# Attention and two mixture stages on one core: which engine copies which transposed bank, and in which order

## What was changed

In the attention, the two banks swap their engines: VectorE copies `t_ps[1]` and ScalarE copies `t_ps[0]`. ScalarE copies the third bank (`next_kq`) before `t_ps[0]`, not after. The copy of the left-over queries' blocks (`copy_rest`, slots 0 to 2) moves from ScalarE to VectorE, behind the copy of `t_ps[1]`. TensorE waits for the copy of `t_ps[0]` only after the lower halves of the third bank's transposes, ahead of the first lower half of `t_ps[0]`; without a third bank in the slot both waits are still at the start. At the end of the kernel the waits for the scatters move from GpSimd's queue to that of SyncE.

```diff
@@ turn_phase (TensorE)
                 if i > 0:
-                    pe.wait_ge(t_out[0], i)
                     pe.wait_ge(t_out[1], i)
...
                     else:
+                        if n == count and i > 0:
+                            pe.wait_ge(t_out[0], i)
                         low_half = tile_half(n - count, 0)
@@ VectorE
             def copy_turned(i):
 
-                dve.wait_ge(t_done[0], i + 1)
+                dve.wait_ge(t_done[1], i + 1)
                 if i > 1:
                     dve.wait_ge(pv_done, i - 1)
-                nc.vector.tensor_copy(pt[i % 2][:, 0, :], t_ps[0][:]).then_inc(t_out[0], 1)
+                nc.vector.tensor_copy(pt[i % 2][:, 1, :], t_ps[1][:]).then_inc(t_out[1], 1)
+
+            def copy_rest(at, s):
+
+                first = rest_blocks * rest_slots.index(s)
+                dve.wait_ge(rest_done, len(rest_slots) * (at - 1) + rest_slots.index(s) + 1)
+                if at > 1 and first == 0:
+                    dve.wait_ge(pv_rest_done, at - 1)
+                nc.vector.tensor_copy(pt_rest[:, first:first + rest_blocks, :].rearrange("p j n -> p (j n)"),
+                                      third_ps[:, 0:rest_blocks * P]).then_inc(rest_out, 1)
...
                     if i is not None:
                         copy_turned(i)
+                    if has_rest(at, s):
+                        copy_rest(at, s)
                     if has_kq(at, s - 1) and kq_piece(at, s - 1) == Q:
                         low_queries(at + 1)
@@ ScalarE (its copy_rest is removed)
             def copy_turned(i):
 
-                act.wait_ge(t_done[1], i + 1)
+                act.wait_ge(t_done[0], i + 1)
                 if i > 1:
                     act.wait_ge(pv_done, i - 1)
-                nc.scalar.copy(pt[i % 2][:, 1, :], t_ps[1][:]).then_inc(t_out[1], 1)
+                nc.scalar.copy(pt[i % 2][:, 0, :], t_ps[0][:]).then_inc(t_out[0], 1)
...
+                    if has_kq(at, s):
+                        next_kq(at, s)
                     if i is not None:
                         copy_turned(i)
                     if at == pairs and s == 1:
                         normalise_end()
-                    if has_kq(at, s):
-                        next_kq(at, s)
-                    if has_rest(at, s):
-                        copy_rest(at, s)
@@ the end: SyncE's queue, and GpSimd's
+            for par in range(2):
+                sp.wait_ge(y_scattered[par], 16 * len(range(par, slot_tiles, 2)))
...
-            for par in range(2):
-                pool.wait_ge(y_scattered[par], 16 * len(range(par, slot_tiles, 2)))
```

## The computation

```python
def _attn_ref(q, k, v):                       # 4 batches, 8 heads, seq 1152, head_dim 64
    q_pool = q.reshape(B, H, S // 2, 2, D).mean(axis=3)          # 576 queries
    scores = scale * np.matmul(q_pool, k.transpose(0, 1, 3, 2))  # 576 x 1152
    scores = scores - np.max(scores, axis=-1, keepdims=True)
    attn = np.exp(scores)
    attn = attn / (np.sum(attn, axis=-1, keepdims=True) + 1e-09)
    return np.matmul(attn, v)

def reference(**kwargs):
    attn_out = _attn_ref(**attn_kwargs)
    x = attn_out.transpose(0, 2, 1, 3).reshape(B * S, H * D)     # 2304 tokens x 512
    x = _moe_ref(x=x, **moe_kwargs)       # x @ w_in, softmax-gated, layer norm, @ w_out
    return _moe2_ref(x=x, **moe2_kwargs)  # top-1 routing to 8 experts, relu(x @ w1) @ w2
```

## Baseline

| What | Value |
| --- | --- |
| Median of three runs | 1019.0 us |
| The profiled execution's own time | 1019.42 us |
| Its span | 1017.2 us |
| TensorE busy | 983.4 us (97%) |
| VectorE busy | 697.3 us (69%) |
| ScalarE busy | 604.5 us (59%) |
| GpSimd busy | 450.2 us (44%) |
| Window 250.00 to 278.50 us, about one pair: TensorE busy | 27.64 of 28.50 us |
| The same window: VectorE, ScalarE, GpSimd busy | 23.48, 22.65, 22.19 us |
| Granted clock of TensorE in that window | 1.00 of full speed |

### One profiled run, no edit

How to read it: one execution, slowest core, us unless ns; L and a number is a source line. 1 busy time by engine, 2 the same in 40 slices (tenths; PEclk the granted TensorE clock), 3 DMA queues, 4 the chain that set the end, 5 groups by cost and what they waited for, 6 DMA issues and landing times.

```text
span 1017.2 us, 24648 instructions
## 1 busy us (share of the span) xinstructions
PE 983.4 (97%) x8598; PEld 725.9 (71%) x8598; DVE 697.3 (69%) x1543; ACT 604.5 (59%) x1358; POOL 450.2 (44%) x525
## 2 busy tenths in 40 slices
PE   8899999999999999999999999989999999999996
PEld 6666666666666666556888888877888888888885
DVE  5788888888888888956699998988856314133111
ACT  5788888888888888754754434363766434244221
POOL 4777777887777777662221221161112111111101
PEclk9899999999999999999999999998999999999999
DMA  5534444444444435223200000054766615111100
GB/s 143 129 96 111 109 105 105 110 106 99 113 113 112 101 97 158 47 84 90 98 22 22 32 22 21 22 196 149 270 237 206 243 43 175 66 42 34 43 22 2
DMA packets 102321, 101.59 MB, mean 100 GB/s; under 512 B 50926, under 2 KB 71406, under 8 KB 102064
## 3 DMA queue, kind: packets, MB, share of 16 engines
q1 hardware_dynamic: 96976, 88.07, 29.8%
q0 software_dynamic: 4000, 11.28, 3.4%
q10 hardware_dynamic: 1216, 0.59, 0.2%
HBM read 74.73 MB, written 11.27 MB: 85 GB/s over the span
## 4 chain that ended last, share of the span: by engine, by line
PE 51%; DVE 1%; DMA 0%; issue 0%; ACT 0%; POOL 0%; DVEq 0%; POOLq 0%
PE wide_ps L976 10%; PE wide_ps L978 10%; PE wide_ps L977 10%; PE o_ps L978 6%; PE o_ps L976 6%; PE o_ps L977 5%; PE t_ps L1457 2%; PE t_ps L1340 2%; PE wide_ps L1415 1%; DMA x_in<-token_rows,source_rows 0%; PE wide_ps L1475 0%; DVE x_lo L1731 0%; DVE token_pick L1736 0%; ACT x_hi L1977 0%; DVE w_split L1672 0%
## 5 line engine op out<-in xcount | busy, mean ns | idle before, releaser
L413 POOL TENSOR_SCALAR probs<-probs,shares,recips 128x576 f32<-128x576 f32 x286 | 232.8, 834 | 76.2 <-DVE recips L718 76.2
L877 ACT ACTIVATE probs<-wide_ps,lows 128x576 f32<-128x576 f32 x288 | 210.9, 738 | 86.0 <-DVE lows L692 84.2
L692 DVE TENSOR_REDUCE lows<-wide_ps 128x1 f32<-128x576 f32 x288 | 205.0, 751 | 62.7 <-PE wide_ps L578 51.4
L617 PE MATMUL pv_ps<-pt,values 128*64 128x512 f32 x576 | 155.4, 618 | 0.5 <-DVE pt L725 0.3
L1272 POOL DMA_INDIRECT out<-junk,target_rows x25 | 29.5, 1179 | 253.7 <-ACT junk L2002 253.4
L518 PE MATMUL t_ps<-ident,probs 64*128 64x64 f32 x2304 | 118.4, 225 | 0.0
L518 PEld LDWEIGHTS t_ps<-ident,probs 64*128 64x128 f32 x2304 | 104.8, 139 | 11.5 <-issue 8.0
L725 DVE COPY pt<-t_ps 128x512 f32<-128x512 f32 x144 | 98.5, 684 | 18.1 <-PE t_ps L518 13.6
L578 PEld LDWEIGHTS wide_ps<-kt_hi,qt_hi 64*128 64x128 f32 x480 | 45.3, 185 | 87.4 <-ACT probs L877 57.9
L1825 DVE TENSOR_TENSOR y_lo<-t_ps,y_hi 128x512 fp32r<-128x512 f32 x50 | 32.2, 685 | 92.0 <-ACT y_hi L1995 92.0
L1560 DVE SCALAR_TENSOR_TENSOR junk<-x_rows,emb 128x512 f32<-128x512 f32 x128 | 94.5, 791 | 0.1
(11 more groups left out here) (303 smaller groups left out, 2269.2 us busy)
## 6 DMA issues: line engine op xcount, KB each, us to landing
w_raw_e<-in_moe_w SPq DMA_DIRECT2D x60, 512.0 KB, 5.6
k_raw<-in_k SPq DMA_DIRECT2D x32, 256.0 KB, 2.9
q_raw<-in_q SPq DMA_DIRECT2D x30, 256.0 KB, 3.2
qt_hi<-qx_hi SPq DMA_DIRECT2D x60, 128.0 KB, 2.9
qt_lo<-qx_lo SPq DMA_DIRECT2D x60, 128.0 KB, 2.6
token_rows<-x_rows SPq DMA_DIRECT2D x18, 256.0 KB, 2.0
values<-in_v SPq DMA_DIRECT2D x32, 128.0 KB, 2.7
values<-in_v SPq DMA_DIRECT2D x64, 64.0 KB, 2.6
```

Of the source, the lines that this page charges most:

```text
L413: nc.gpsimd.tensor_scalar(where, where, raises[:, par, s, c:c + 1], recips[:, par, s:s + 1], ALU.mult, ALU.mult).then_inc(norm_done if c e ...
L617: last = nc.tensor.matmul(pv_ps[rows(h), :], values[pair % 2][:, h, j, :], pt[i % 2][:, :, h * main // 2:(h + 1) * main // 2], start=(j == 0),
L692: nc.vector.tensor_reduce(lows[:, g % 2, s, c:c + 1], s_ps[c][:, :, 0:part], AX.XY, ALU.max, negate=True).then_inc(low_done[c], 1)
L877: nc.scalar.activation(two_halves(probs(g, s)[:])[:, :, columns(c)], s_ps[c][:, :, 0:part], ACT.Exp, bias=lows[:, g % 2, s, c:c + 1], scal ...
```

## Forecast, written ahead of the run

TensorE was taken to bound the attention, busy 27.64 of 28.50 us. Per pair, 0.5 us lost at slot 4 less 0.4 us gained in slots 6 and 0 gave +0.1 us, +1.5 us in all: 1020.5 us, range 1010.5 to 1025.5.

## On the chip

The edit hardly moved the run time (+0.42%).

The changed kernel takes 1022.9 us, the median of five runs (1021.85 to 1024.49), against 1019.0 us before. The ratio is 1.0042, with a 95% interval of 1.003 to 1.0054, so the kernel became slower by about 4 us. The span of the profiled execution grew from 1017.2 to 1019.9 us; it is the shortest of the five, at 1021.85 us of its own time.

What follows compares the result with a forecast made beforehand.

Steps and rivals of the forecast that it cites:

- the loss in slots 2 to 4: VectorE's slot 2 copy delays slot 3's maxima 0.3 us, ScalarE's queries-first order adds 0.47 us; slot 4's transposes 0.5 us late.
- Removing the three waits at the third bank: TensorE's first third-bank transposes in slots 6, 0, 2: waits of about 0.3, 0.3, 0.24 us go; 0.2 us kept in slots 6 and 0.
- the gain of slot 2: Slot 2's wait of about 0.24 us for ScalarE's left-over copy goes; already counted inside slot 4's 0.5 us loss.
- The sum of a pair: Attention, each pair: +0.5 us at slot 4 less 0.4 us in slots 6 and 0, so +0.1 us.
- The later scatter waits add nothing: Kernel's end: the later scatter waits, like the mixture stages, were to add nothing to the time.
- The strongest way to the other side: VectorE's copy fits its gaps, slot 4 at most 0.1 us late: 0.6 us a pair gained, about 1010 us; faster had 0.33.

## Review

### Why the prediction was right: the waits moved instead of going

The forecast was 1020.5 us, in a range of 1010.5 to 1025.5 us, and slower was the likeliest outcome by a little (0.38, against 0.33 for faster). The kernel took 1022.9 us against 1019.0 us. The direction was right, the loss in slots 2 to 4 was right in mechanism and size, and the whole was put too low.

In what follows a slot is the time from one score tile's first matmul to the next one's, nine slots make a pair, and the attention has sixteen pairs.

The main cause of the loss is that VectorE, given the copies of the left-over queries' blocks, has the maxima of slot 3 ready too late, and that ScalarE then copies the queries before its turned copy, for which TensorE waits in slot 4. Relieving either engine in the changed kernel won back more than the loss. With a copy of 0.68 us (that of the finished pair to `x_t`) moved from VectorE to ScalarE ahead of slot 3's exponentials it took 1014.6 us, and with the queries and tails copied second, the keys still first, it took 1014.6 us too.

The two parts cost more together than apart. With VectorE's added copies as the only change the kernel took 1022.47 us, 3.3 us more than the kernel before it was timed beside. With ScalarE's new order and the swapped banks but without those copies it took 1018.2 us, 0.9 us less; this kernel also had the later scatter waits, which alone gave 1.7 us, so that order and swap cost about 0.8 us (an estimate from the two runs). That is 4.1 us for the parts, against 5.6 us for both (the measured 3.9 us and the 1.7 us that the scatter waits gave back). Each of these times is uncertain by about 1 us, but the pairs say the same: 0.1 us longer with the copies alone, 0.05 us shorter with the order alone, and 0.22 us longer with both.

**Removing the three waits at the third bank.** I had said that slots 0, 2 and 6 lose 0.3, 0.24 and 0.3 us to waits at the bank that the left-over blocks, keys, queries and tails share, and that 0.2 us each stay as gain in slots 0 and 6. Slot 0 went from 3.21 to 2.97 us and slot 6 from 3.14 to 2.96 us, together 0.42 us against 0.4 us forecast. Slot 5 gave a further 0.12 us that I had not seen.

**Slots 1 to 4 lose 0.5 us, the gain of slot 2 included.** Slot 2 became 0.46 us shorter, slot 3 became 0.45 us longer and slot 4 0.56 us longer, a sum of 0.55 us. The mechanism was the one forecast. VectorE copies the left-over block (0.55 us) ahead of the copy to `x_t` and the maxima of slot 3, ScalarE then waits 1.06 us for the first maximum, and its turned copy comes behind the copy of the queries, so that TensorE waits 0.38 us for the exponentials and 0.34 us for the turned copy. I had put that copy's end at 259.8 us and the start of slot 4's transposes at 259.9 us on the timeline of the kernel before. On the new timeline they are at 259.63 and 259.78 us, but there slot 2 begins 0.16 us earlier (252.16 against 252.32 us), so that counted from the start of slot 2 both came out within 0.05 us of the forecast. What I had not named is the wait for the exponentials at the scores of slot 4. Two single moves part the shares. With the copy to `x_t` moved from VectorE to ScalarE in the changed kernel, slot 3 fell from 3.21 to 2.79 us and slot 4 to 3.15 us. With the keys alone still copied first, slot 4 fell from 3.34 to 2.93 us. With both, slots 3 and 4 took 2.79 and 2.78 us, as before the change, and the kernel 1007.21 us.

**Where slot 2's gain went.** Slots 2 and 3 together last 5.93 us before and 5.92 us after. They lasted 5.89 us with the left-over copies on VectorE as the only change, 5.91 us with them on ScalarE in the new order, 5.92 us with the one of slot 2 on ScalarE, and 5.74 us with the third bank copied second again. With the copy to `x_t` off VectorE they fell to 5.50 us. So removing the wait in slot 2 gained little while VectorE had its other work: what the wait took, VectorE had as time to be ready for slot 3.

**The sum of a pair was mis-sized.** It was forecast at +0.1 us and was +0.22 us (27.14 against 26.92 us), 2.6 us over the thirteen pairs that can be compared. The term that I left out is slot 7, whose transposes, like those of slot 4, go into the two turned banks alone and so wait for both: the copies of the tails, now first on ScalarE in slot 6, set its turned copy back by 0.32 us (267.13 to 267.45 us in the timeline), and the slot went from 3.55 to 3.75 us. It returned to 3.55 us with the queries and tails copied second.

**The last pair was left out.** I took all pairs as equal. In the last one VectorE also casts weights and had no gap left, and the pair went from 28.37 to 30.07 us, 1.7 us in one place. From the maxima of slot 1 to those of slot 2 VectorE took 1.50 us longer. The added copy was 0.46 us of that; the other 1.04 us came from a weight cast that now met a GpSimd instruction in another order (last section). With ScalarE doing the left-over copies of this pair alone it was 28.15 us and the kernel 1021.44 us, 1.5 us less. That is the second largest term of the loss.

**"The later scatter waits add nothing" was wrong.** Moving the waits from GpSimd's queue to SyncE's alone, on the kernel before, gave 1017.57 us against 1019.27 us, by the interval 0.8 to 2.6 us faster. The step from the last scatter's issue to the end fell by 1.3 us. So the rest of the change costs about 5.6 us, more than the measured 3.9 us.

**A term of 1.3 us after the attention stays open.** In the second stage ScalarE waits for the load of the expert embeddings for 3.8 us, where it was 2.4 us. The waits of the two kernels at this load, before and then after:

```profile
  DMA emb<-in_moe_expert_emb: 2.4, 1
```

```profile
  DMA emb<-in_moe_expert_emb: 3.8, 1
```

The wait is 2.4 to 2.6 us in the kernel before and in the two that changed only the scatter waits or only the left-over copies, and 3.7 to 4.7 us in the nine others, all of which have the swapped banks. The stretch from slot 4 of the last pair to the last scatter's issue goes with it: 588.6 to 589.8 us in the first three, 590.1 to 591.9 us in the nine. The load is issued at the same point of the program and lands 7.1 to 7.3 us after its issue in the three and 8.5 to 9.4 us in the nine. No run tells why.

**That the forecast came so near is in part luck.** It put 1.5 us on the pairs and nothing elsewhere. The profiled spans differ by 2.6 us in the thirteen pairs, 1.7 us in the last one and 1.3 us in the stretch behind it, less 1.3 us at the end and 1.6 us at the start. Four of these five terms were not in the sum, and two of them, the start as far as is known by chance, offset the other two.

**The strongest way to the other side** was that VectorE's added copy would fit into its gaps, for 1010 us. Its bet was that slot 4's transposes would be late by 0.1 us at most. It didn't fit: VectorE ran for 2.13 us without a gap from its turned copy to the maxima of slot 3, where it was 1.67 us before. But a time below that was to be had by taking other work off VectorE. With keys first, the copy to `x_t` on ScalarE and the last pair's left-over copies on ScalarE the kernel took 1004.37 us, ratio 0.9855 (0.984 to 0.987).

### What to carry to other kernels

A wait of the bound engine may be the time in which another engine catches up. Before removing it, follow that other engine into the next slot, and see what it still has to do before its next deadline. Choose the order of two copies slot by slot, by which of them the next slot asks for first, and look at the pairs at either end by themselves, since side work there may have used up the gaps already.

### What the runs showed of the hardware

- Where the program's last waits stand matters: with the waits for the scatters on GpSimd the step from the last scatter's issue to the end was 6.6 and 6.7 us, with them on SyncE 5.3 to 5.4 us. On the kernel before that move alone gave 1017.57 us against 1019.27 us.
- In the kernel after, a VectorE cast of 128x1024 from SBUF to SBUF took 0.69 us in slot 2 of the last pair and 1.85 us in slot 1, while GpSimd ran the subtraction of the keys:

```profile
416.40 1.41 POOL L424 TENSOR_TENSOR kt_lo<-kt,kt_hi 128x576 fp32r<-128x576 f32 x1
```

In GpSimd's timeline of the kernel after it started at 416.40 us, 0.11 us ahead of the cast, and ended at 417.81 us, after which the cast took another 0.55 us. In the kernel before the cast started first (415.12 against 415.47 us) and took 0.81 us, and the same subtraction took 1.74 us, not 1.41 us. The 0.81 us hold a meeting of their own: that cast began while GpSimd's cast of the keys ran (414.72 to 415.38 us), and ended 0.55 us after it. The Trainium skill, in "SBUF — State Buffer", section "Who interferes with whom", says that a cast in a two-port mode and a GpSimd instruction exclude each other, and that the one that issues first makes the other wait for its whole length. The rows agree in both orders. In all seven kernels in which the subtraction began 0.1 us ahead of the cast, the cast took 1.84 or 1.85 us. No run took GpSimd's work away, so this is read from traces and not tested.
